# Attention, MLP and routed experts in one kernel: searched order of the opening, chunk 7 routed in columns, later choice of experts, ring unrolled, scores of groups 5 to 8 in quarters

**Trace summary.** How to read it: one execution, slowest core, us unless ns; L and a number is a source line. 1 busy time by engine, 2 the same in 40 slices (tenths; PEclk the granted TensorE clock), 3 DMA queues, 4 the chain that set the end, 5 groups by cost and what they waited for, 6 DMA issues and landing times.

```text
span 688.5 us, 14197 instructions
## 1 busy us (share of the span) xinstructions
PE 665.6 (97%) x5192; PEld 581.0 (84%) x5192; DVE 486.4 (71%) x961; ACT 360.3 (52%) x791; POOL 254.3 (37%) x231
## 2 busy tenths in 40 slices
PE   7798999999999999999999999999999999999994
PEld 6676888888888888888888888888888998999994
DVE  5896777876777795786696687689589754464461
ACT  5545576555664565556556556644453243533530
POOL 4411343443352444353343345345553332221221
PEclk9999999999999999999999999999999999999998
DMA  9815131162156222134115115002658899999940
GB/s 281 276 58 164 40 95 53 39 93 62 63 92 109 77 57 83 45 88 87 40 46 132 39 40 126 14 19 45 245 167 258 258 397 393 370 340 354 354 148 2
DMA packets 62948, 97.20 MB, mean 141 GB/s; under 512 B 23126, under 2 KB 27222, under 8 KB 62880
## 3 DMA queue, kind: packets, MB, share of 16 engines
q1 hardware_dynamic: 59264, 91.01, 43.5%
q0 software_dynamic: 3168, 4.51, 2.1%
q10 hardware_dynamic: 448, 0.79, 0.4%
HBM read 84.97 MB, written 13.73 MB: 143 GB/s over the span
## 4 chain that ended last, share of the span: by engine, by line
PE 80%; DVE 10%; issue 4%; DMA 3%; ACT 3%; SPq 0%; DVEq 0%; POOLq 0%; ACTq 0%
PE Y L715 24%; PE H L687 16%; PE H L822 11%; PE OB L840 10%; PE PTB L687 8%; PE OB L648 3%; PE SB_ L627 2%; PE SB_ L635 2%; PE Y L729 1%; DVE a_sb L1272 1%; DVE a_sb L1266 1%; DVE g_sb L1285 1%; DVE u_sb L1252 1%; DMA wout<-moe_w_out 1%; DMA xs<-y_rows,blk_tok 1%
## 5 line engine op out<-in xcount | busy, mean ns | idle before, releaser
L1701 POOL TENSOR_TENSOR q_sb<-n_sb,r_sb 128x512 f32<-128x512 f32 x72 | 94.0, 1306 | 270.6 <-ACT r_sb L986 155.9
L715 PE MATMUL Y<-wout_hi,g_hi 128*128 128x512 f32 x272 | 111.3, 409 | 3.4 <-ACT g_hi L992 3.1
L687 PE MATMUL H<-x_hi,win_hi 128*128 128x256 f32 x384 | 111.3, 290 | 0.6 <-DVE x_lo L1201 0.5
L687 PE MATMUL H<-x_hi,win_lo 128*128 128x256 f32 x384 | 108.0, 281 | 0.0
L687 PE MATMUL H<-x_lo,win_hi 128*128 128x256 f32 x384 | 107.9, 281 | 0.0
L715 PE MATMUL Y<-wout_lo,g_hi 128*128 128x512 f32 x272 | 107.5, 395 | 0.0
L1707 POOL TENSOR_TENSOR g_lo<-g_sb,g_hi 128x512 fp32r<-128x512 f32 x68 | 88.2, 1296 | 2.4 <-ACT g_hi L992 1.9
L822 PEld LDWEIGHTS H<-xT,w 128*128 128x128 f32 x768 | 87.6, 192 | 1.0
L822 PE MATMUL H<-xT,w 128*128 128x128 f32 x768 | 88.0, 276 | 0.0
L1252 DVE TENSOR_SCALAR u_sb<-e_sb 128x512 f32<-128x512 f32 x72 | 36.5, 508 | 62.3 <-ACT e_sb L977 61.6
L687 PEld LDWEIGHTS H<-x_hi,win_hi 128*128 128x128 f32 x384 | 72.3, 188 | 5.2 <-issue 2.9
(11 more groups left out here) (219 smaller groups left out, 1397.8 us busy)
## 6 DMA issues: line engine op xcount, KB each, us to landing
w<-moe_w SPq DMA_DIRECT2D x23, 2048.0 KB, 10.2
kT<-k_T SPq DMA_DIRECT2D x32, 256.0 KB, 3.3
vw<-v_w SPq DMA_DIRECT2D x32, 256.0 KB, 3.2
y_rows<-ytile SPq DMA_DIRECT2D x36, 128.2 KB, 7.5
out_rows<-ytile SPq DMA_DIRECT2D x36, 128.0 KB, 2.6
win<-moe_w_in SPq DMA_DIRECT2D x8, 512.0 KB, 8.6
qbd<-q_T SPq DMA_DIRECT2D x64, 64.0 KB, 2.6
wout<-moe_w_out SPq DMA_DIRECT2D x8, 512.0 KB, 8.3
```

The source lines that it names most:

```text
L687: last = nc.tensor.matmul(HM3[J % 3][:, f, :], wt[:, j, d, f * P:(f + 1) * P], xt[:, c % 2, d, :], start=(n == 0), stop=(n == 3 * DB - 1))
L715: last = nc.tensor.matmul(Y[t][:, :], gt[:, J % 2, lo:lo + P], wt[:, 2 * j + f, :], start=(j == 0 and f == 0 and wt is wout_hi and gt is g ...
L1701: nc.gpsimd.tensor_tensor(q_sb[:, :], n_sb[:, J % 2, :], r_sb[:, J % 2, :], ALU.mult).then_inc(q_ok, 1)
```

**Starting point.**

- time, median of 3 runs: 689.06 us (688.34 to 690.7)
- profiled execution: time, span: 690.12 us, 688.5 us
- TensorE matmuls busy: 665.6 us (97%)
- VectorE busy: 486.4 us (71%)
- ScalarE busy: 360.3 us (52%)
- GpSimd busy: 254.3 us (37%)
- mean granted TensorE clock: 0.993 of full speed

**Task.**

```python
# 1. attention, 4 batches x 8 heads, 576 positions, head size 64, causal window of 64
scores = scale * q @ k.T;  scores = where(0 <= i - j < 64, scores, -1e9)
x = softmax(scores) @ v                     # -> 2304 tokens x 512
# 2. MLP, 512 -> 2048 -> 512
h = x @ w_in;  g = h * tanh(softplus(h));  x = g @ w_out
# 3. routed experts, 8 of 512 -> 1024 -> 512, one for each token
logits = x @ w_gate;  e = argmax(logits);  go = (x @ w_skip) > 0
out = x;  out[go] = x + softmax(logits)[e] * (relu(x @ w1[e]) @ w2[e])
```

**Change tried.** The order of the opening is changed on all engines, and on the queue that loads the weights. `QUAD` falls from 9 to 5, so that groups 5 to 8 have their scores by 64x64 quarters (`scores_tiled`) and no longer by four full 128x128 products. Chunk 7 is routed in columns like chunks 0 to 6, `pick_first`, `pick_second` and `early_tokens` come one step later, and blocks 8 to 27 of the ring are written out, each in its own guard with a constant number. The diff leaves out ScalarE's part: the order of its opening, and `y_T_out` for chunk 7 as for the others.

```diff
--- before.py
+++ after.py
@@ -293,10 +293,10 @@
 
         HI_POOL = (0, 2, 4, 6, 8)
         HI_ACT = (10, 12, 14, 9, 11, 13, 15, 1, 3, 5, 7)
-        LO_DVE = (0, 2, 4, 6, 8, 12, 14, 10, 9, 11, 13, 15, 1, 3, 5, 7)
+        LO_DVE = (0, 2, 4, 6, 8, 12, 14, 10, 11, 13, 9, 15, 1, 3, 5, 7)
         RAW = 4
         OPENING = 6
-        QUAD = 2 * NB + 1
+        QUAD = NB + 1
 
         def group(G):
 
@@ -324,16 +324,17 @@
 
         def route_at(c, j):
 
-            return None if c == 0 else j - 1 if c == NC - 1 else j
-
-        def in_columns(c):
-
-            return c < NC - 2
+            return None if c == 0 else j
 
         def columns_at(J):
 
             c, j = divmod(J, NJ)
-            return c - 1 if c > 0 and j == 2 and in_columns(c - 1) else None
+            return c - 1 if c > 0 and j == 2 else None
+
+        def back_at(J):
+
+            c, j = divmod(J, NJ)
+            return c - 1 if c > 0 and j == (3 if c == NC - 1 else 4) else None
 
         def x_at(J):
 
@@ -343,11 +344,10 @@
 
             for b in range(2, NE):
                 block_of(b, b // RING, b % RING)
-            with eng.Fori(NE // RING, LOOPS) as i:
-                with ExitStack() as guards:
-                    for n in range(RING):
-                        guards.enter_context(eng.If(i * RING + n < nblk))
-                        block_of(i * RING + n, i, n)
+            with ExitStack() as guards:
+                for b in range(NE, NBLK):
+                    guards.enter_context(eng.If(nblk > b))
+                    block_of(b, b // RING, b % RING)
 
         def third(b):
 
@@ -444,12 +444,12 @@
             load_group(5, 1)
             for s in (8, 3, 10, 5, 12):
                 load_slice(s)
-            load_group(6, 0)
             for s in (7, 14):
                 load_slice(s)
-            load_group(7, 1)
+            load_group(6, 0)
             for s in (9, 11, 13, 15):
                 load_slice(s)
+            load_group(7, 1)
             sp.wait_ge(consts, 2)
             sp.dma_start(wrt[:, :, 0:NE + 1], w_rt.rearrange("(d p) n -> p d n", p=P)).then_inc(wrt_in, 16)
 
@@ -544,11 +544,10 @@
             nblk = sp.value_load(cbi_i[0:1, NV - 1:NV], min_val=NE, max_val=NBLK)
             for b in range(EARLY + 1, NE):
                 load_block(b, b // RING, b % RING)
-            with sp.Fori(NE // RING, LOOPS) as i:
-                with ExitStack() as guards:
-                    for n in range(RING):
-                        guards.enter_context(sp.If(i * RING + n < nblk))
-                        load_block(i * RING + n, i, n)
+            with ExitStack() as guards:
+                for b in range(NE, NBLK):
+                    guards.enter_context(sp.If(nblk > b))
+                    load_block(b, b // RING, b % RING)
             sp.wait_ge(y_out[0], 128 * 6)
             sp.wait_ge(y_out[1], 128 * 5)
 
@@ -739,10 +738,7 @@
                 elif final:
                     pe.wait_ge(y1_ok, 1)
                 elif not final:
-                    if in_columns(c):
-                        pe.wait_ge(yT_ok, c * 2 + 1)
-                    else:
-                        pe.wait_ge(lg_ok, c * 2 + 1)
+                    pe.wait_ge(yT_ok, c * 2 + 1)
                     beside = scores_at((c + 1) * NJ + 1)
                     if beside:
                         pe.wait_ge(masked_ok, masked(beside[0] * 4 + beside[1]))
@@ -785,20 +781,16 @@
                 if gp:
                     probs_T(*gp)
                 route = route_at(c, j)
-                if route == 0:
-                    y_T(c - 1, 0)
-                if route == 2 and not in_columns(c - 1):
-                    logits(c - 1, 1)
-                if route == 4 and in_columns(c - 1):
-                    logits_back(c - 1)
+                if route in (0, 2):
+                    y_T(c - 1, route // 2)
+                if back_at(J) is not None:
+                    logits_back(back_at(J))
                 down_hi(J)
-                if route == 0 and not in_columns(c - 1):
-                    logits(c - 1, 0)
-                if route == 1:
-                    y_T(c - 1, 1)
                 down_lo(J)
                 if gp:
                     weigh_v(*gp, columns_at(J))
+                elif columns_at(J) is not None:
+                    logits_columns(columns_at(J)).then_inc(pv_ok, 1)
                 if c > 0 and j == 5:
                     ranks(c - 1)
 
@@ -844,7 +836,7 @@
                     last.then_inc(bz_ok, 1)
 
             pe.wait_ge(ones_ok, 1)
-            keep_warm(28)
+            keep_warm(36)
             scores_first(0)
             scores_first(1)
             scores_first(2)
@@ -859,35 +851,37 @@
             keep_warm(4)
             weigh_v_first(1)
             probs_T_first(3)
+            scores(1, 0)
             weigh_v_first(2)
             weigh_v_first(3)
-            scores(1, 0)
             up(0)
             up(1)
             probs_T(1, 0)
+            up(2)
             weigh_v(1, 0)
-            scores(1, 1)
-            up(2)
+            scores_tiled(0, 1, 1)
             down_raw(0)
+            up(3)
             probs_T(1, 1)
-            up(3)
-            scores(1, 2)
             down_raw(1)
             weigh_v(1, 1)
+            scores_tiled(0, 1, 2)
             up(4)
+            down_raw(2)
             probs_T(1, 2)
             up(5)
             weigh_v(1, 2)
-            down_raw(2)
-            scores(1, 3)
+            up(6)
+            scores_tiled(0, 1, 3)
             down_raw(3)
-            up(6)
+            up(7)
             probs_T(1, 3)
-            up(7)
-            scores(2, 0)
-            down(4)
+            down_hi(4)
+            scores_tiled(0, 2, 0)
             weigh_v(1, 3)
-            down(5)
+            down_lo(4)
+            down_hi(5)
+            down_lo(5)
             for J in range(OPENING, NC * NJ):
                 tick(J)
             rows_T(1, 0, 1)
...
@@ -1460,12 +1452,10 @@
                     mish_n(J + 1)
                 if gp:
                     normalise(*gp)
+                if c == NC - 1 and j == 4:
+                    logits_back_out(c - 1)
                 mish_g(J)
-                if route_at(c, j) == 0 and not in_columns(c - 1):
-                    logits_out(c - 1, 0)
-                if route_at(c, j) == 2 and not in_columns(c - 1):
-                    logits_out(c - 1, 1)
-                if route_at(c, j) == 4 and in_columns(c - 1):
+                if back_at(J) is not None and c < NC - 1:
                     logits_back_out(c - 1)
                 if gx:
                     x_lo_out(*gx, columns_at(J - 1))
@@ -1479,9 +1469,9 @@
                     step, count = steps(rstep, (c - 1) * RSTEPS + 8)
                     gate_and_row(c - 1, step)
                     assert count[0] == RSTEPS - 7, count
-                if c == NC - 2 and j == 7:
+                if c == NC - 1 and j == 0:
                     pick_first()
-                if c == NC - 1 and j == 0:
+                if c == NC - 1 and j == 1:
                     pick_second()
                 if c == NC - 1 and j in (3, 5):
                     rest_of_w2(0, 0, j - 3)
@@ -1503,61 +1493,61 @@
             normalise_first(1)
             soften_first(3)
             normalise_first(2)
+            normalise_first(3)
             rest_of_slice(0)
-            normalise_first(3)
             x_lo_out_first(0)
             x_lo_out_first(1)
+            soften(1, 0)
             x_lo_out_first(2)
+            x_lo_out_first(3)
             rest_of_slice(2)
-            x_lo_out_first(3)
-            soften(1, 0)
+            normalise(1, 0)
             rest_of_slice(4)
             dve.wait_ge(consts, 2)
             mish_n(0)
-            normalise(1, 0)
             rest_of_slice(6)
-            rest_of_slice(8)
             mish_a(0)
             mish_n(1)
+            mish_b(0)
+            mish_c(0)
             soften(1, 1)
-            mish_b(0)
-            x_lo_out(1, 0)
-            mish_c(0)
+            rest_of_slice(8)
             mish_a(1)
-            rest_of_slice(12)
             normalise(1, 1)
             mish_b(1)
             mish_n(2)
+            x_lo_out(1, 0)
             mish_c(1)
+            rest_of_slice(12)
             rest_of_slice(14)
+            mish_n(3)
             mish_a(2)
             rest_of_slice(10)
             soften(1, 2)
             mish_b(2)
-            mish_n(3)
+            x_lo_out(1, 1)
             mish_c(2)
-            x_lo_out(1, 1)
             normalise(1, 2)
+            mish_n(4)
+            rest_of_slice(11)
+            rest_of_slice(13)
             mish_a(3)
-            mish_n(4)
             mish_b(3)
+            mish_c(3)
+            mish_a(4)
+            mish_b(4)
+            x_lo_out(1, 2)
+            mish_n(5)
             rest_of_slice(9)
-            rest_of_slice(11)
-            mish_c(3)
-            rest_of_slice(13)
-            x_lo_out(1, 2)
```

(45 more changed lines are left out.)

**Effect.** The kernel now needs 0.91% less time.

The kernel after takes 682.9 us (median of 4 runs, 681.44 to 684.56) and the kernel before, in the same comparison, 688.96 us (688.34 to 690.7). The ratio is 0.9909, 95% interval 0.9879 to 0.9938: 6.1 us or 0.9% faster, 0.9 us above the 682.0 us that were forecast. The profiled executions lie farther apart than the medians: 690.12 us before and 681.44 us after, with spans of 688.5 and 679.8 us. The 6.1 us may be too small: the kernel before, run 61 more times beside the experiments, had medians of 691.1 to 692.8 us and not 688.96 us.

The account below looks back on a forecast made before the run. TensorE was taken to bound the kernel, close to 100% busy from 70 us to the end at 680 us. Terms: 3.5 - 0.3 + 1.0 + 1.2 + 1.2 + 0.5 = 7.1 us saved, so 682.0 us, range 677.5 to 687.0 us.

Parts of the forecast that it names:

- only TensorE's work, its gaps and the last 8 us count: Whole kernel: a change counts only if it takes work from TensorE, fills its gaps or shortens the last 8 us.
- The opening: Up to 70 us: some 7 us of TensorE's gaps and lost clock, half won back by the new order, 3.5 us.
- Eight more warming products: In the opening: the eight added warming products cost about 0.3 us.
- Four groups scored by 64x64 quarters: Scores of four groups: 0.7 us each in quarters, not 1.05 us as full products; 1.0 us saved after small losses.
- The picks: Last chunk: with `pick_first` a step later, TensorE's wait of 1.43 us for `g_hi` gives 1.2 us back.
- the logits of chunk 7: Chunk 7's logits take 1.9 us; in columns 0.3 us and 0.2 us for transposes: 1.4 us less, 1.2 counted.
- The ring: Expert blocks: unrolling gives only the issue time behind the last block, about 0.5 us.
- The strongest way to slower: New gap in the opening, longer fall of the clock, unrolled code fetched at the jump: 692 us; chance of slower 0.06.

Follow-up runs that it names:

- run 61: Not a label, a count: the kernel before, unchanged, was run 61 more times beside the experiments, with medians of 691.1 to 692.8 us.

**Why the prediction was right.**

The prediction was 682.0 us with a range of 677.5 to 687.0 us, and the kernel took 682.9 us against 688.96 us. The main cause is the opening: in the profiled executions chunk 0 was through 7.0 us earlier of 8.7 us in all, where the prediction had 4.2 us for it. The direction and the place were right. That the sum came out to within 0.9 us is partly luck: an opening counted too small met a last chunk counted too large (1.5 us and not 2.4), 0.4 us lost among the expert blocks, and a comparison in which the kernel before ran faster (688.96 us) than in the three later ones (691.1 to 692.8 us).

- **That only TensorE's work, its gaps and the last 8 us count.** Right. From step 8 to step 56 the two executions keep the same distance to within 0.2 us, while the order of the other engines changed nothing there.
- **The opening: half of 7 us of gaps and lost clock, 3.5 us.** Right in kind, too small. With nothing but the loads' order changed, TensorE's idle time after its first product with `g_raw` fell from 2.15 to 0.07 us, chunk 0 was through 4.65 us earlier (2.4 to 3.1 us where no fall of the clock enters the comparison), and the kernel took 0.9949 of before (0.9918 to 0.998). The slices that VectorE waited 4.0 us for had been queued behind a load whose buffer was not free. With the old order of operations on TensorE, VectorE and ScalarE put back into the kernel after, chunk 0 came 4.8 us later, by estimate 2.8 us for the clock at half speed and 2.0 us for the order, and the kernel took 687.51 us. Half of the gaps was too cautious: 1.7 us of the 7 was one fall of the clock, which with the new sequences was seen in one of seven profiled executions, and in six of seven with the old.
- **Eight more warming products: 0.3 us.** Right in kind. With 28 in place of 36 the first scores came 0.55 us earlier in the one pair and chunk 0 was through 0.1 to 0.6 us earlier against four kernels; the kernel took 681.71 us (4 runs), and the clock did not fall.
- **Four groups scored by 64x64 quarters: 1.0 us.** Nearly right in the new order, 0.5 to 0.9 us by the time at which chunk 0 was through. Put into the kernel before alone, they were not seen (ratio 1.0004, 0.9971 to 1.0036): there TensorE waits for VectorE, 3.6 us in all for `g_raw` and not 3.2 us, and the clock was at half speed for 10.2 us of the opening and not 3.4 us.
- **The picks: 1.2 us, and the logits of chunk 7: 1.2 us.** Here two steps failed, though the range took it. The logits in columns were read as 0.3 us and 0.2 us of transposes for a chunk, as if the 8 and 2 records of a long stretch were two chunks'; they are one chunk's, 0.6 and 0.4 us, so 0.9 us is saved of the 1.9 us. And the two savings were added as if each stood for itself. Alone, neither gave anything (the last two chunks took 0.3 us more with the later picks and 0.3 us less with the columns). In the kernel before, the later picks alone moved the wait of 1.43 us from step 64 to step 66, where it was 1.70 us, because VectorE stood 3.68 us for the old logits first; the columns alone saved TensorE's work and gave nearly all of it back as a wait of 1.63 us in step 68. Together they gave 1.5 us and not 2.4. The wait in step 68 was built by the routing in columns itself: ScalarE waited 2.3 us for the columns before the activation, GpSimd came late by it, and VectorE's operation on the expert's weights ended 1.09 us after GpSimd's, however early it began. With the columns read out later and the weights landing in four parts, both at once, the wait of 1.64 us fell to 0.31 us; with either alone it was 1.17 and 1.64 us.
- **The ring: 0.5 us.** Right in sign, for the wrong reason. With the ring alone unrolled the time behind the last product fell from 8.79 to 7.96 us, by 0.75 us of empty turns of the loop on GpSimd ahead of its drain and not by the issue of the last scatter, which stayed as it was.
- **The strongest way to slower, 692 us** (a new gap in the opening, a longer fall of the clock, unrolled code to fetch): none of it was seen in the kernel after, and no wait there was put down to code. The new gaps in the opening, 1.04 and 0.90 us, are smaller than the 1.92 and 1.27 us that they replace.

The medians differ by 6.1 us and the profiled executions by 8.7 us. The profiled before was 1.2 us above its median, the profiled after 1.5 us below. Single executions scatter by as much. With the same products in them, the expert blocks took 168.2 us in the kernel before and up to 172.0 us in another, by waits for gathered rows and for `hT_lo` and in that one also by a fall of the clock; and the opening, with the same code in it, ended between 92.9 and 94.95 us.

**What to carry to other kernels.**

A load that waits for a buffer holds up every load behind it in its queue, so loads whose buffers are free go first: here four transfers issued 20 us earlier brought the kernel, alone, to 0.9949 of its time. Savings that stand one step apart on engines with fixed order need not add up, here 0.3 us and -0.3 us alone and 1.5 us together: before summing them, follow what each leaves the next engine waiting for, and test them together as well as alone. A loop with a data-dependent number of turns can have a cost behind the last work, on the engine that finishes the kernel, here 0.75 us. And one profiled pair is one pair: the same opening code differed by 2 us between executions.

**What was not expected of the hardware.**

- GpSimd's drain behind its last scatter takes 5.0 us (683.34 to 688.31 us before; from the scatter's end at 674.59 to 679.57 us after), and the kernel ends with it. It was in both kernels and untouched.
- VectorE's subtraction of 1.2 us ended 1.08 to 1.09 us after the end of a GpSimd tensor_tensor that ran beside it, in three kernels, however early it had begun (2.23 us long in the longest).
- In seven of fourteen profiled executions the granted clock fell to half in the opening, for 3.4 or 6.8 us at a time, beginning between 12 and 36 us; in one it fell again for 3.4 us among the expert blocks, at 565 us. Of four executions with the same wait of 1.9 us before the same product, one fell there and three did not.
